# Layer 2's second product with its operands swapped

## The edit

In layer 2's second product g now stands: each block of 128 tokens of g_hi is loaded as weights and meets 384 columns, the high and the low part of the chunk's 192 output weights side by side; the same block of g_lo meets 192 columns, the high part alone. A pair has eight matmuls of each kind. The result has tokens on the partitions, four blocks in four PSUM banks; its two halves (columns 0 to 191 and 192 to 383) are added by a copy on ScalarE and one addition on VectorE that writes the tile to be stored. The six transposes and their copies go. The four banks are the third slot and the two accumulators of layer 1 together, so layer 2 has two slots, and runs its first product two pairs ahead in place of three.

```diff
+LEAD2 = 2
+        if side_by_side:
+            self.out = sb(f"out{n}", [P, ff // P, 2, d], F32R)
+            self.out_a_hi, self.out_a_lo = (self.out[:, :, a, 0:P] for a in range(2))
+            self.out_b = self.out[:, :, :, P:d]
+            return
...
-        slots = [ps(f"slot{n}", [P, 1024]) for n in range(3)]
-        acc_a = ps("acc_a", [P, TOK])
-        acc_b = ps("acc_b", [P, TOK])
+        slots = [ps(f"slot{n}", [P, 1024]) for n in range(2)]
+        upper = ps("upper", [P, 4 * TOK])
+        slots.append(upper[:, 0:1024])
+        acc_a, acc_b = upper[:, 2 * TOK:3 * TOK], upper[:, 3 * TOK:]
+        acc_out = upper[:].rearrange("p (q n) -> p q n", q=4)
...
         def first_product(pe, s, layer, slot, before, i, c, turn_sem, turn_count):
             r, t = c % PAIRS, c // PAIRS
-            if before[r] == "turn" and turn_count is not None:
+            if s.earlier:
+                if isinstance(i, int) and i * IT_PAIRS + c < 2:
+                    pe.wait_ge(s1.g_ready, ALL_PAIRS + c - 2)
+                else:
+                    pe.wait_ge(s2.g_ready, pairs(i, c - 1))
+            elif before[r] == "turn" and turn_count is not None:
...
+        def second_product2(pe, i, c):
+            r, t = c % PAIRS, c // PAIRS
+            b = c % G_BUFS
+            if r == 0 and t == 0 and isinstance(i, int) and i == 0:
+                pe.wait_ge(s1.g_ready, ALL_PAIRS)
+                pe.wait_ge(s1.y_a_ready, TILES)
+                pe.wait_ge(s1.y_b_ready, TILES)
+            elif r == 0:
+                pe.wait_ge(out_taken, tiles(i, t + 1))
+            wait_hi(pe, s2, i, c)
+            for half in range(2):
+                k = 2 * r + half
+                for q in range(BLOCKS):
+                    n = slice(half * TOK + q * P, half * TOK + (q + 1) * P)
+                    pe.matmul(acc_out[:, q, 0:2 * D], lhsT=g_hi[:, b, n],
+                              rhs=layers[1].out[:, k].rearrange("p a d -> p (a d)"), start=(k == 0), stop=False)
+            pe.wait_ge(s2.g_lo_ready, pairs(i, c + 1))
+            for half in range(2):
+                k = 2 * r + half
+                for q in range(BLOCKS):
+                    n = slice(half * TOK + q * P, half * TOK + (q + 1) * P)
+                    mm = pe.matmul(acc_out[:, q, 0:D], lhsT=g_lo[:, b, n], rhs=layers[1].out[:, k, 0, :],
+                                   start=False, stop=(k == CHUNKS - 1))
+            mm.then_inc(s2.g_free, 1)
...
-        def take_last_output(act, i, t):
...
-        def take_last_output_b(dve, i, t):
...
+        def take_output_lo(act, i, t):
             act.wait_ge(s2.g_free, pairs(i, G_BUFS + PAIRS * (t + 1)))
...
+            act.wait_ge(out_taken, tiles(i, t + 1))
+            act.activation(out_lo, acc_out[:, :, D:2 * D], ACT.Copy).then_inc(out_lo_taken, 1)
+
+        def take_output2(dve, i, t):
+            dve.wait_ge(out_lo_taken, tiles(i, t + 1))
+            dve.wait_ge(out_free, tiles(i, t + 1))
+            dve.tensor_tensor(out_t[:], acc_out[:, :, 0:D], out_lo, ALU.add).then_inc(out_taken, 1)
...
-        def turn_output(pe, i, t):
...
         def dve_layer2(dve):
             def step(i, c):
                 t, k = body(c)
...
                 if c >= 1 and k == PAIRS:
-                    take_last_output_b(dve, i, t)
-                if pair_exists(i, c + LEAD):
+                    take_output2(dve, i, t)
+                if pair_exists(i, c + LEAD2):
...
                 if c >= 1 and k == PAIRS - 1 and tile_exists(i, t + 2):
                     sum_mid(dve, i, t + 2)
-                if pair_exists(i, c + LEAD):
-                    g_hi_on_dve(dve, s2, i, c + LEAD)
+                if pair_exists(i, c + LEAD2):
+                    g_hi_on_dve(dve, s2, i, c + LEAD2)
```

More of the change, by code:

```diff
@@ L33, with __init__ @@
 LEAD = 3
+LEAD2 = 2
 G_BUFS = 4
 class Weights:
-    def __init__(self, sb, n, w_in, w_out):
+    def __init__(self, sb, n, w_in, w_out, side_by_side=False):
         ff, d = w_out.shape
@@ L108, in sem @@
             return ctx.enter_context(nc.semaphore(name))
-        layers = [Weights(sb, 1, w_in1, w_out1), Weights(sb, 2, w_in2, w_out2)]
+        layers = [Weights(sb, 1, w_in1, w_out1), Weights(sb, 2, w_in2, w_out2, side_by_side=True)]
         stage = sb("stage", [P, STAGE])
@@ L126, in mixed_ffn_kernel @@
         g_lo = sb("g_lo", [P, G_BUFS, 1024], F32R)
-        y_a = sb("y_a", [P, TOK])
-        y_b = sb("y_b", [P, TOK])
-        y_b2 = sb("y_b2", [P, TOK // 2])
+        y = sb("y", [P, 2 * TOK])
+        y_a, y_b = y[:, 0:TOK], y[:, TOK:]
+        out_lo = y[:, 0:BLOCKS * D].rearrange("p (q d) -> p q d", q=BLOCKS)
         out_t = sb("out_t", [P, BLOCKS, D])
@@ L149, in mixed_ffn_kernel @@
         mix_step = sem("mix_step")
-        out_turned = sem("out_turned")
+        out_lo_taken = sem("out_lo_taken")
         out_taken = sem("out_taken")
@@ L184, in mixed_ffn_kernel @@
         FIRST_PIECES, EARLY_PIECES = 2, 4
-        stages = [phase[:, 2, :], phase[:, 0, :], phase[:, 1, :], g[:, 0, :], g[:, 1, :], stage[:]]
+        stages = [phase[:, 0, :], phase[:, 1, :], phase[:, 2, :], g[:, 0, :], g[:, 1, :], stage[:]]
         STAGE_ONLY = 5
@@ L241, in first_product @@
                     pe.wait_ge(s.g_ready, pairs(i, c - back + 1))
-                elif s.earlier:
-                    pe.wait_ge(s.earlier.g_ready, ALL_PAIRS + c - back + 1)
             if r == 0:
@@ L263, in second_product @@
                 pe.wait_ge(s.y_a_ready, tiles(i, t))
-            elif r == 0 and s.earlier:
-                pe.wait_ge(s.earlier.y_a_ready, TILES)
             b = c % G_BUFS
@@ L270, in part_a @@
                 for k, n in halves:
-                    mm = pe.matmul(acc_a[:], lhsT=weights[:, k, :], rhs=src[:, b, n],
+                    mm = pe.matmul(acc_a, lhsT=weights[:, k, :], rhs=src[:, b, n],
                                    start=(first and k == 0), stop=(last and k == CHUNKS - 1))
@@ L276, in part_b @@
                 for k, n in halves:
-                    mm = pe.matmul(acc_b[:], lhsT=layer.out_b[:, k, :, :].rearrange("p a d -> p (a d)"),
+                    mm = pe.matmul(acc_b, lhsT=layer.out_b[:, k, :, :].rearrange("p a d -> p (a d)"),
                                    rhs=src[:, b, n], start=(first and k == 0),
@@ L290, in second_product @@
                 pe.wait_ge(s.y_b_ready, tiles(i, t))
-            elif r == 0 and s.earlier:
-                pe.wait_ge(s.earlier.y_b_ready, TILES)
             if r == 0:
@@ L318, in take_output @@
             act.wait_ge(s1.y_free, tiles(i, t + 1))
-            act.activation(y_a[:], acc_a[:], ACT.Copy).then_inc(s1.y_a_ready, 1)
-            act.activation(y_b[:], acc_b[:], ACT.Copy).then_inc(s1.y_b_ready, 1)
-        HALF = TOK // 2
-        def take_last_output(act, i, t):
+            act.activation(y_a, acc_a, ACT.Copy).then_inc(s1.y_a_ready, 1)
+            act.activation(y_b, acc_b, ACT.Copy).then_inc(s1.y_b_ready, 1)
+        def take_output_lo(act, i, t):
             act.wait_ge(s2.g_free, pairs(i, G_BUFS + PAIRS * (t + 1)))
[L326 to L329, removed]
-        def take_last_output_b(dve, i, t):
[L332 to L335, removed]
+            act.wait_ge(s2.y_free, 1)
+            act.wait_ge(out_taken, tiles(i, t + 1))
[4 more added lines that the diff above has]
+            dve.tensor_tensor(out_t[:], acc_out[:, :, 0:D], out_lo, ALU.add).then_inc(out_taken, 1)
         def hi_count(s, i, c):
@@ L413, in mixed_ffn_kernel @@
         SPLIT_STEP = IT_PAIRS - PAIRS + 2
-        slot1, before1 = slot_plan(LEAD + 1)
-        slot2, before2 = slot_plan(LEAD, 1)
-        assert slot2[0] == (slot1[PAIRS - 1] + 1) % 3
+        slot1, before1 = slot_plan(LEAD + 1, 1)
+        slot2 = {r: r % 2 for r in range(PAIRS)}
+        assert [slot1[r] for r in (PAIRS - 3, PAIRS - 2, PAIRS - 1)] == [0, 1, 2]
         mix_steps = {3: 3, 4: 3, 5: 2, 6: 2, 7: 3, 8: 1}
@@ L749, in tile @@
                 sp.wait_ge(s1.y_a_ready, tiles(i, t + 1))
-                sp.dma_start(dst[0:P], y_a[:]).then_inc(s1.stored, 16)
+                sp.dma_start(dst[0:P], y_a).then_inc(s1.stored, 16)
                 sp.wait_ge(s1.y_b_ready, tiles(i, t + 1))
-                sp.dma_start(dst[P:2 * P], y_b[:]).then_inc(s1.stored, 16)
+                sp.dma_start(dst[P:2 * P], y_b).then_inc(s1.stored, 16)
                 sp.wait_ge(s1.stored, tiles(i, t + 1, 32))
@@ L821, in step @@
                     pe.sem_inc(s2.g_free, G_BUFS)
-                if pair_exists(i, c + LEAD):
-                    t = (c + LEAD) // PAIRS
-                    first_product(pe, s2, layers[1], slot2, before2, i, c + LEAD, out_taken,
-                                  tiles(i, t + 1))
+                if pair_exists(i, c + LEAD2):
+                    first_product(pe, s2, layers[1], slot2, None, i, c + LEAD2, None, None)
                 if c >= 0 and pair_exists(i, c):
[L827 to L830, removed]
+                    second_product2(pe, i, c)
```

(33 more changed lines are left out.)

## The computation

```python
def _moe_ref(x, w_in, w_out):
    h = x @ w_in
    g = h * np.cos(h)
    return (g @ w_out).astype(np.float32)

def _moe2_ref(x, w_in, w_out):
    h = x @ w_in
    g = np.where(h > 0.0, h, np.exp(np.minimum(h, 0.0)) - 1.0)
    return (g @ w_out).astype(np.float32)

def reference(x, weight, moe_w_in, moe_w_out, moe2_w_in, moe2_w_out):
    x = attn(x, weight).reshape(B * S, D)          # the convolution
    x = _moe_ref(x, moe_w_in, moe_w_out)
    return _moe2_ref(x, moe2_w_in, moe2_w_out)
```

## Where the time went without the edit

| | before |
|---|---|
| time, median of 3 (lowest to highest) | 2454.98 us (2454.45 to 2455.74) |
| the profiled execution: time, span | 2453.79 us, 2452.0 us |
| TensorE matmul (PE) busy | 2403.5 us, 98% of the span |
| weight load (PEld) busy | 1968.6 us, 80% |
| VectorE (DVE) busy | 1650.4 us, 67% |
| ScalarE (ACT) busy | 1587.4 us, 65% |
| GpSimd (POOL) busy | 1367.6 us, 56% |
| granted clock of TensorE, mean | 0.997 of full speed |

### Its profile

How to read it: one execution, slowest core, us unless ns; L and a number is a source line. 1 busy time by engine, 2 the same in 40 slices (tenths; PEclk the granted TensorE clock), 3 DMA queues, 4 the chain that set the end, 5 groups by cost and what they waited for, 6 DMA issues and landing times.

```text
span 2452.0 us, 31206 instructions
## 1 busy us (share of the span) xinstructions
PE 2403.5 (98%) x10688; PEld 1968.6 (80%) x10688; DVE 1650.4 (67%) x1840; ACT 1587.4 (65%) x1810; POOL 1367.6 (56%) x589
## 2 busy tenths in 40 slices
PE   5999999999999999999999999999999999999999
PEld 3788888888888888887878888888888888888887
DVE  7889898898988989888774444444444444444443
ACT  4777777777777777778775555555555555555554
POOL 1555555555555555565665555555555555555554
PEclk9999999999999999999999999999999999999999
DMA  3010010100101101011101101101100101101100
GB/s 95 18 35 26 26 34 17 34 30 21 34 17 34 34 17 43 27 49 38 52 30 33 39 26 32 38 26 32 38 26 32 38 26 32 38 26 32 39 13 13
DMA packets 84095, 79.27 MB, mean 32 GB/s; under 512 B 25681, under 2 KB 62545, under 8 KB 84049
## 3 DMA queue, kind: packets, MB, share of 16 engines
q1 hardware_dynamic: 84049, 78.67, 10.6%
HBM read 49.29 MB, written 29.36 MB: 32 GB/s over the span
## 4 chain that ended last, share of the span: by engine, by line
PE 66%; ACT 10%; issue 9%; DVE 7%; POOL 6%; DVEq 0%; DMA 0%; POOLq 0%; ACTq 0%; SPq 0%
PE acc_a L271 19%; PE acc_b L277 13%; PE slot L252 7%; PE slot L256 7%; PE slot L255 7%; PE slot L253 7%; PE slot L254 7%; POOL g_lo L369 6%; ACT phase L526 4%; DVE phase L626 2%; ACT phase L534 2%; DVE mixed L580 2%; ACT phase L517 2%; DVE g_hi L357 1%; DVE g L637 1%
## 5 line engine op out<-in xcount | busy, mean ns | idle before, releaser
L369 POOL TENSOR_TENSOR g_lo<-g,g_hi 128x1024 fp32r<-128x1024 f32 x512 | 1254.8, 2451 | 1055.6 <-DVE g_hi L357 857.6
L875 DVE SCALAR_TENSOR_TENSOR g<-phase,slot 128x1024 f32<-128x1024 f32 x256 | 312.6, 1221 | 613.9 <-ACT phase L846 595.8
L844 ACT ACTIVATE phase<-slot 128x1024 f32<-128x1024 f32 x256 | 263.4, 1029 | 495.6 <-PE slot L256 495.6
L252 PE MATMUL slot<-xa_hi,in_a_hi 128*128 128x512 f32 x1024 | 404.5, 395 | 14.6 <-DVE g L637 5.7
L637 DVE TENSOR_TENSOR g<-phase,slot 128x1024 f32<-128x1024 f32 x256 | 311.4, 1216 | 150.3 <-ACT phase L534 148.9
L253 PE MATMUL slot<-xa_lo,in_a_hi 128*128 128x512 f32 x1024 | 400.2, 391 | 0.0
L255 PE MATMUL slot<-xb,in_b_hi 128*128 128x512 f32 x1024 | 400.1, 391 | 0.0
L254 PE MATMUL slot<-xa_hi,in_a_lo 128*128 128x512 f32 x1024 | 400.0, 391 | 0.0
L256 PE MATMUL slot<-xb,in_b_lo 128*128 128x512 f32 x1024 | 399.6, 390 | 0.0
L517 ACT ACTIVATE phase<-slot 128x1024 f32<-128x1024 f32 x256 | 262.1, 1024 | 197.3 <-PE slot L256 197.2
L357 DVE CAST g_hi<-g 128x1024 fp32r<-128x1024 f32 x448 | 347.1, 775 | 10.1
(11 more groups left out here) (75 smaller groups left out, 2432.1 us busy)
## 6 DMA issues: line engine op xcount, KB each, us to landing
x_raw<-mid SPq DMA_DIRECT2D x64, 256.0 KB, 2.8
x_raw<-in_x SPq DMA_DIRECT2D x32, 384.0 KB, 3.5
out<-out_t SPq DMA_DIRECT2D x32, 384.0 KB, 2.6
mid<-y_a SPq DMA_DIRECT2D x32, 256.0 KB, 2.1
mid<-y_b SPq DMA_DIRECT2D x32, 256.0 KB, 2.2
x_t<-mid SPq DMA_DIRECT2D x64, 128.0 KB, 3.3
x_raw<-in_x SPq DMA_DIRECT2D x32, 128.0 KB, 3.3
stage<-in_moe_w_out SPq DMA_DIRECT2D x4, 512.0 KB, 4.1
```

Source lines behind the costliest of these rows:

```text
L252: pe.matmul(dst, lhsT=layer.in_a_hi[:, f], rhs=xa_hi[:, b, :], start=True, stop=False)
L369: pool.tensor_tensor(g_lo[:, c % G_BUFS, :], g[:, c % 2, :], g_hi[:, c % G_BUFS, :].bitcast(F32), ALU.subtract).then_inc(s.g_lo_ready, 1)
```

## A guess before measuring

TensorE alone was taken to bound layer 2. A tile of 8 x 2.27 + 7 x 2.26 + 3.24 = 37.2 us, 0.3 more, adds 10 us over 32; the shorter tail returns 1 to 2: likeliest 2463 us, range 2430 to 2560.

## Measured

Slower: a run takes 1.7% more time than it did.

The changed kernel takes 2497.54 us (median of 4; 2496.81 to 2499.4) against 2454.91 us of the kernel before: the ratio is 1.0174, 95% interval 1.0161 to 1.0187, 42.6 us slower. The time lies inside the stated range and on the forecast side, 34 us above the likeliest case.

A forecast was written before the change was run, and what follows sets the result against it.

The forecast's parts named there:

- stated range: Whole kernel: the time was forecast to lie between 2430 and 2560 us.
- forecast side: Whole kernel: slower than before was held likeliest, at 0.6, against 0.25 for faster and 0.15 for the same.
- likeliest case: Whole kernel: 2463 us, from a layer 2 tile that takes 0.3 us more, 32 times.
- The new operand order gains no matmul time: Layer 2's second product on TensorE: 2.26 us a pair against 2.27, as loads no longer hide behind 192 columns.
- The strongest case for faster: Layer 2's second product: loads hide wholly behind 192 columns, 2.13 us a pair, 36.3 a tile, about 2434 us in all.
- the slow rival: Layer 2's second product: narrow fp32r matmuls stream at a quarter speed, 4.0 us a pair, near 2880 us; one chance in five.
- The transposes saved 0.66 us a tile: Layer 2 on TensorE: the transposes that the change removes took 0.66 us of each tile.
- The wait of about 1 us: Layer 2, each tile: TensorE arrives after 4.53 us, but VectorE's addition of the old sums is done only after 5.5.
- the tile's sum of 37.2 us: Layer 2 on TensorE: first products, second products and the wait make 37.2 us a tile, 0.3 more than before.

## Review

### Why the prediction was right in its direction and short in its size

The main cause: the change puts a new wait on TensorE, the engine that bounds layer 2. The next tile's sums may not start before VectorE has read the old ones, and VectorE does so only behind g, sum_mid (the sum that prepares a later tile's input) and g_hi of another pair. With that addition moved ahead of sum_mid and g_hi and nothing else changed, the time fell from 2497.5 to 2458.7 us: 38.8 us, where the whole change had cost 42.6.

- **The new operand order gains no matmul time: right.** The prediction put a pair's second product at 2.26 us against 2.27, with a weight load of 0.11 us as the floor of the 192-column matmuls. Measured are 1.41 us for the eight wide ones and 0.89 for the eight narrow ones, 2.30 together. With the narrow ones cut to 128 columns the time stayed at 2497.4 us, so there is a floor that the columns don't set; that it is the load is argued and not shown, since no run changed the loads. The Trainium skill ("TensorE: Matmul & The Clock Gate", section "LDWEIGHTS (loading the stationary operand)") gives a load's time in ns as its columns over 1.2; the estimate from it for 128 columns is 107 ns. This case's 0.111 us from start to start is near it.
- **The strongest case for faster, loads that hide behind 192 columns, did not occur:** they cost 0.111 us each where that case had 0.093; nor did the slow rival, fp32r matmuls of 192 columns at a quarter of the speed: 0.111 us is a third of the 0.32 us that it would take.
- **The transposes saved 0.66 us a tile: right**, as far as the account shows, which closes within 3 us with it; they were not tried alone.
- **The wait of about 1 us: right mechanism, a little small.** The order of VectorE's work was read correctly: the addition was the last of four jobs. VectorE's side came out almost to the number: from the end of the record of a first product's last matmul to the start of the next second product the prediction had 5.5 us, and 5.53 were measured. But the sum counted TensorE's 4.53 us from one pitch (0.227) behind that matmul's start, 0.16 earlier than the end of its record (0.39). The wait, forecast at 0.97, cost 1.18 us a tile: it lacked 0.16 by this slip and 0.09 for the first weight load behind the wait, which was exposed, and the longer pair, by which TensorE came 0.07 later, gave a little back.
- **The step that failed is the tile's sum of 37.2 us, 0.3 more than before; it measured 38.00, 1.1 more.** Two terms were too small. Each pair, the wait apart, took 4.60 us, where the sum had 2.27 + 2.26 = 4.53, which makes 0.56 us a tile: 0.04 a pair lies in the second product. The last 0.03 lies in the first product, whose own matmuls had not changed; a step in it takes 0.230 us (nine in 2.07) in place of 0.227, and why stays open. The other term is the wait, 0.21 us a tile. Over 32 tiles this is some 26 us of the 34 us missed.
- **A term was missing: TensorE's program.** Sixteen matmuls of second product in place of ten make the loop body of four tiles 832 matmuls long, with as many loads, in place of 664 with the transposes. TensorE stood still for 10.7 us at the loop's restarts, after two of which its granted clock fell to 0.5 for some 3 us, and the instruction queue moved 83 blocks in place of 27. With TensorE's loop halved to two tiles, the blocks fell to 26, the idle time went, and the time fell by 12.7 us. The Trainium skill ("Runtime: NRT & Kernel Launch", section "Instruction fetch mechanics") says that TensorE's instruction memory holds 2048 instructions, refilled in blocks of 256, and that a branch to a place outside a window of two pages forces a fetch before work can go on. The 56 more blocks, eight a pass over seven passes, and the idle time at the restart agree with such a fetch. Where the limit lies stays open: 664 matmuls with their loads, more than five blocks of 256, restarted without idle time, so a window of two pages does not hold for TensorE here, and 832 with theirs are 1664 instructions, fewer than 2048, and still cost the eight blocks a pass.
- **What was luck:** that the time lies in the range says little, for the range was 130 us wide and had no term for the restarts.

With the addition moved ahead and TensorE's loop halved, both together, the same matmuls take 2448.6 us, 0.24% under the kernel before. Of these 6 us some 3 are the 21 us of transposes less about 18 us of longer pairs; the rest lies at the two ends of the layer and was not taken apart. So the operand order itself is worth almost nothing here; the 42.6 us are the price of where its addition stood and of how long its loop body became.

### What to carry to other kernels

Swapping the operands of a product saves nothing when each matmul becomes so narrow that a floor other than its columns sets its cost, 0.111 us here, most likely the next weight load, which no longer hides behind it: before counting columns, compare the time that a matmul's columns take with that of its load. When one accumulator has no second buffer, whoever empties it must do so first, not in its place in a queue: moving one VectorE instruction ahead of two others was worth 38.8 us. And more and shorter instructions on a looped engine can cost time at each restart; look at the instruction queue's blocks and at idle time put down to issue.

### What the runs showed of the hardware

- A loop body of 664 matmuls on TensorE restarted with no idle time in layer 2; one of 832 stood still for 1.5 to 2.0 us at each of six restarts and its instruction queue moved eight more blocks a pass; one of half that length, restarted twice as often, cost nothing that shows.
- After two of these six restarts, where TensorE had stood idle for 1.71 and 2.01 us, its granted clock was 0.51 and 0.50 in windows of 2 us behind them, the 1.2 GHz level, and a pair took 6.24 and 6.27 us in place of 4.66 to 4.69; after the other four, with 1.51 to 1.91 us of idle time, it did not fall so.
- fp32r matmuls of 192 and of 128 columns cost the same, 0.111 and 0.112 us from start to start, behind a weight load each, while 384 columns cost 0.176 and 512 cost 0.227; no row shows a slower stream for narrow fp32r operands.
